# Nine held weight pieces, a combine of 32-row float32 matmuls, and the first turn of g moved to the end of its own step

### Which function is being tuned?

```python
# attention: B=4, H=8, S=768, head_dim 64; chunks of 32 see 16 left, 8 right, 8 memory keys
x = attn(q, k, v, mem_k, mem_v)            # then to [3072, 512]
h = x @ w_in                               # [3072, 2048]
P = a[0] + a[1]*h + a[2]*h*h + a[3]*h*h*h
Q = 1.0 + abs(b[0])*abs(h) + abs(b[1])*h*h
g = P / (Q + 1e-6)
x = g @ w_out                              # [3072, 512]
logits = x @ phi                           # [3072, 32], 8 experts of 4 slots
d = exp(logits - logits.max(0)); d /= d.sum(0) + 1e-9
slot_input = d.T @ x                       # [32, 512]
for e in range(8):                         # w1 [512, 1024], w2 [1024, 512] each
    slot_out[e] = maximum(slot_input[e] @ w1[e], 0) @ w2[e]
c = exp(logits - logits.max(1)); c /= c.sum(1) + 1e-9
return c @ slot_out                        # [3072, 512]
```

### Which lines change?

Buffers: pT now lies in sc, ab is one buffer for both parities, and the denominator and its inverse are computed in place in h2, so qq goes. The room holds nine early weight pieces instead of seven (loaded until step 6), and the places behind them are three in the temporaries and six in wout; the ring has 41 places for 39. ScalarE gets two waits with this: for q of the block before ahead of Abs, for g of two blocks before ahead of Square.

Order of the loop: the transposes of the first block of g of a tile stand at the end of that tile's own step, behind the scores, instead of between the first and the second w_in block of the next step; ScalarE's copy of them comes ahead of its reads of h.

Combine: before, c was split in a high and a low part, turned by 48 float32 matmuls against the identity, and multiplied as f32r matmuls of 128 rows (the four products of the parts stacked) with the slot rows, split likewise. Now c stays whole: VectorE scales it in an order in which one block of 128 columns holds 32 slot columns of four tiles, six transposes turn it, and float32 matmuls of 32 rows, four row groups in turn, each to a bank of its own, multiply it with the slot rows, which one ScalarE copy keeps.

```diff
@@ -51,15 +51,13 @@
         sc = sb("sc", [P, HP, 2, SLOTK])
-        pT = sb("pT", [P, HP * P])
         x_hi = sb("x_hi", [P, 2, KD * P], f32r)
...
         hs = sb("hs", [P, 2, 512])
-        ab = sb("ab", [P, 2, 512])
+        ab = sb("ab", [P, 512])
         h2 = sb("h2", [P, 2, 512])
         tt = sb("tt", [P, 2, 512])
-        qq = sb("qq", [P, 2, 512])
-        early = sb("early", [P, 7168])
+        early = sb("early", [P, 9216])
         wout = sb("wout", [P, FT, DM])
@@ -77,18 +75,18 @@
         xn = sc
+        pT = sc[:, :, :, :].rearrange("p a b c -> p (a b c)")
         w_raw = [x.rearrange("p (k n) -> p k n", n=512)
...
         emask, pc, bc = cst[:, o:o + 2], cst[:, o + 2:o + 6], cst[:, o + 6:o + 8]
-        c_hl = gT[:, 4:16, :].rearrange("p a (t h s) -> p (a t) h s", h=2, s=NS)
+        c_all = gT[:, 4:10, :].rearrange("p a b -> p (a b)")
         aT = gT[:, 0:4, :]
...
         so = g[:, 1, 0:512]
-        s_hi = g[:, 1, 512:1024]
         sip = g[:, 1, 1024:1536]
@@ -103,7 +101,7 @@
             "w_hi", "w_lo", "qT", "hs", "early", "g", "wout"))
-        EARLY, ATT, WF, LATE, LEFT_G, TMP = 7, 3, 16, 2, 2, 5
+        EARLY, ATT, WF, LATE, LEFT_G, TMP = 9, 3, 16, 2, 2, 3
         assert offset["x_hi"] >= in_att + ATT * QB and offset["hs"] >= in_att + (ATT + LATE) * QB
@@ -113,7 +111,7 @@
         spots += [in_tmp + QB * i for i in range(TMP)]
-        spots += [in_wout + QB * i for i in range(4)]
+        spots += [in_wout + QB * i for i in (0, 1, 2, 3, 6, 7)]
         RING = len(spots)
@@ -132,8 +130,9 @@
-        cT4 = nc.alloc_sbuf_tensor_at("cT4", [P, N, P], f32r, offset=in_wout + 16 * QUARTER)
-        s4 = nc.alloc_sbuf_tensor_at("s4", [P, DM], f32r, offset=in_wout + 16 * QUARTER + 4 * N * P)
+        cT = nc.alloc_sbuf_tensor_at("cT", [P, N // 4, P], f32, offset=in_wout + 4 * QB)
+        s_rows = nc.alloc_sbuf_tensor_at("s_rows", [P, DM], f32, offset=in_wout + 4 * QB + N * P)
+        assert N * P + 4 * DM <= 2 * QB
@@ -143,7 +142,7 @@
-        o_bank = [[at[:, 0, :], at[:, 1, :], gb[:, :]], [at[:, 2, :], sl[:, :], at[:, 0, :], at[:, 1, :], gb[:, :]]]
+        o_bank = [at[:, 0, :], at[:, 1, :], gb[:, :], at[:, 2, :], sl[:, :]]
         h_banks = [hb[:, 0:2, :], at[:, 0:2, :]]
@@ -285,7 +283,7 @@
                 load_v(n)
-                if n < 6:
+                if n < 7:
                     for i in range(2 * (n - 2), min(2 * n - 2, EARLY)):
@@ -309,8 +307,8 @@
                     sp.wait_ge(g_done, N * FC)
-                elif i == RING - 4 or i == RING - 2:
-                    sp.wait_ge(si_psum, (i - RING + 4) // 2 + 1)
+                elif RING - 6 <= i < RING and (RING - i) % 2 == 0:
+                    sp.wait_ge(si_psum, (1, 2, 4)[(i - RING + 6) // 2])
                 elif i >= RING:
@@ -496,8 +494,6 @@
                     logits(*prev2)
-                if prev:
-                    g_transposes(*prev, 0)
                 if here:
@@ -546,6 +542,8 @@
                     scores(*nxt2)
+                if here:
+                    g_transposes(*here, 0)
@@ -604,24 +602,22 @@
                     if grp:
-                        pe.wait_ge((cT_act, cT_dve)[half], N // 8)
+                        pe.wait_ge((cT_act, cT_dve)[half], 1)
                     for j in range(4):
...
             def combine_turns():
-                pe.wait_ge(comb_step, 8)
-                for j in range(N // 4):
-                    if j < 2:
-                        pe.wait_ge((hT_act, hT_dve)[j], 1)
-                    else:
-                        pe.wait_ge((cT_act, cT_dve)[j % 2], j // 2)
-                    for m in range(4):
-                        x = c_hl[:, 4 * j + m, :, :].rearrange("p a b -> p (a b)")
-                        for r in (slice(0, 2 * NS), slice(2 * NS, 4 * NS)):
-                            i = mm((gb, mb)[j % 2][r, m * P:m * P + P], x, ident[:, :], start=True, stop=True)
-                    i.then_inc(cT_psum, 1)
+                pe.wait_ge(comb_step, 7)
+                pe.wait_ge(hT_act, 1)
+                for m in range(4):
+                    i = transpose(gb[:, m * P:m * P + P], c_all[:, m * P:m * P + P])
+                i.then_inc(cT_psum, 1)
+                pe.wait_ge(hT_dve, 1)
+                for m in range(2):
+                    i = transpose(mb[:, m * P:m * P + P], c_all[:, (4 + m) * P:(5 + m) * P])
+                i.then_inc(cT_psum, 1)
@@ -646,21 +642,26 @@
                 cs = slice(HC * ch, HC * ch + HC)
-                pe.wait_ge(s4_act, ch + 1)
-                pe.wait_ge(s4_dve, 2 * ch + 2)
+                pe.wait_ge(s_kept, ch + 1)
                 if ch == 0:
                     pe.wait_ge(hT_act, 2)
-                for j in range(PAIRS):
-                    q = PAIRS * ch + (j - len(o_bank[ch]) if j >= len(o_bank[ch]) else -1)
-                    if q >= 1:
-                        pe.wait_ge((o_dve, o_act)[q % 2], q // 2 + 1)
-                        pe.wait_ge((o_act, o_dve)[q % 2], (q + 1) // 2)
-                    elif q == 0:
-                        pe.wait_ge(o_dve, 1)
+                    pe.wait_ge(cT_act, 1)
+                    pe.wait_ge(cT_dve, 1)
+                nb = len(o_bank)
+                for a in range(PAIRS // 4):
                     for m in range(2):
-                        i = mm(o_bank[ch][j % len(o_bank[ch])][:, HC * m:HC * m + HC], cT4[:, 2 * j + m, :], s4[:, cs],
-                               start=True, stop=True)
-                    i.then_inc(o_psums, 1)
+                        for r in range(4):
+                            j = 4 * a + r
+                            q = PAIRS * ch + (j - nb if j >= nb else -1)
+                            if m == 0 and q >= 0:
+                                pe.wait_ge((o_dve, o_act)[q % 2], q // 2 + 1)
+                            if m == 0 and q >= 1:
+                                pe.wait_ge((o_act, o_dve)[q % 2], (q + 1) // 2)
+                            rows = slice(NS * r, NS * r + NS)
+                            i = mm(o_bank[j % nb][:, HC * m:HC * m + HC], cT[rows, 2 * a + m, :], s_rows[rows, cs],
+                                   start=True, stop=True)
+                            if m == 1:
+                                i.then_inc(o_psums, 1)
@@ -712,19 +713,20 @@
                 need(act, poly_step, 3 * (m - 1))
-                need(act, q_done, m - 1)
                 A(hs[:, e, :], hb[:, e, :], ACT.Copy).then_inc(h_copied, 1)
-                A(ab[:, e, :], hb[:, e, :], ACT.Abs, scale=bc[:, 0:1])
+                need(act, q_done, m)
+                A(ab[:, :], hb[:, e, :], ACT.Abs, scale=bc[:, 0:1])
+                need(act, g_done, m - 1)
                 A(h2[:, e, :], hb[:, e, :], ACT.Square).then_inc(h_read, 1)
...
                 act.wait_ge(q_done, m + 1)
-                A(qq[:, e, :], qq[:, e, :], ACT.Ln, bias=cq[:, 0:1]).then_inc(ln_done, 1)
+                A(h2[:, e, :], h2[:, e, :], ACT.Ln, bias=cq[:, 0:1]).then_inc(ln_done, 1)
...
                 act.wait_ge(ln_done, m + 1)
-                A(qq[:, e, :], qq[:, e, :], ACT.Exp, scale=-1.0).then_inc(r_done, 1)
+                A(h2[:, e, :], h2[:, e, :], ACT.Exp, scale=-1.0).then_inc(r_done, 1)
@@ -785,13 +787,17 @@
                     part_copy(*prev2)
+                if prev and not drain and n != 2:
+                    gT_copy(*prev, 0)
                 if here:
...
                     part_copy(*prev2)
-                if prev:
+                if n == 2:
+                    gT_copy(*prev, 0)
+                if drain:
                     gT_copy(*prev, 0)
@@ -867,20 +873,20 @@
                 if grp:
-                    act.wait_ge(cT_psum, N // 4)
+                    act.wait_ge(cT_psum, 2)
                 A(hT[grp][:, 0:4, :].rearrange("p a b -> p (a b)"), gb[:, :], ACT.Copy).then_inc(hT_act, 1)
-                for j in range(0, N // 4, 2) if grp == 0 else ():
-                    act.wait_ge(cT_psum, j + 1)
+                if grp == 0:
+                    act.wait_ge(cT_psum, 1)
                     act.wait_ge(si_psum, FC)
-                    A(cT4[:, 4 * j:4 * j + 4, :].rearrange("p a b -> p (a b)"), gb[:, :], ACT.Copy).then_inc(cT_act, 1)
+                    A(cT[:, 0:4, :].rearrange("p a b -> p (a b)"), gb[:, :], ACT.Copy).then_inc(cT_act, 1)
             for ch in range(2):
...
                 act.wait_ge(rep_psum, ch + 1)
-                A(s4[0:64, cs], mb[0:64, cs], ACT.Copy).then_inc(s4_act, 1)
+                A(s_rows[:, cs], mb[:, cs], ACT.Copy).then_inc(s_kept, 1)
                 for j in range(1 - PAIRS * ch % 2, PAIRS, 2):
...
                     act.wait_ge(o_psums, q + 1)
-                    A(o_out(ch, j), o_bank[ch][j % len(o_bank[ch])], ACT.Copy).then_inc(o_act, 1)
+                    A(o_out(ch, j), o_bank[j % len(o_bank)], ACT.Copy).then_inc(o_act, 1)
@@ -928,7 +934,7 @@
                 dve.wait_ge(h_read, m + 1)
```

(36 more changed lines are left out.)

### What does the profiler show before the change?

How to read it: one execution, slowest core, us unless ns; L and a number is a source line. 1 busy time by engine, 2 the same in 40 slices (tenths; PEclk the granted TensorE clock), 3 DMA queues, 4 the chain that set the end, 5 groups by cost and what they waited for, 6 DMA issues and landing times.

```text
span 527.4 us, 15890 instructions
## 1 busy us (share of the span) xinstructions
PE 509.8 (97%) x6610; PEld 387.0 (73%) x6610; DVE 445.0 (84%) x828; ACT 401.3 (76%) x778; POOL 0.2 (0%) x4
## 2 busy tenths in 40 slices
PE   8899999999999999999999999999999999999983
PEld 7667877877787778778777877787787777645543
DVE  5898999999999999999999999999999999642143
ACT  1878989888988898898889888988988898512032
POOL 0000000000000000000000000000000000000000
PEclk9999999999999999999999999999999999999996
DMA  8983275335122311312131322113122227999997
GB/s 346 416 334 119 64 262 180 121 105 181 43 93 70 103 43 62 101 57 87 62 103 43 88 74 78 68 62 102 58 87 61 83 81 289 412 408 409 408 410 298
DMA packets 23400, 85.31 MB, mean 162 GB/s; under 512 B 2593, under 2 KB 2721, under 8 KB 21409
## 3 DMA queue, kind: packets, MB, share of 16 engines
q1 hardware_dynamic: 23184, 84.09, 43.6%
q10 hardware_dynamic: 144, 0.20, 0.1%
HBM read 77.99 MB, written 6.29 MB: 160 GB/s over the span
## 4 chain that ended last, share of the span: by engine, by line
PE 89%; DMA 4%; ACT 2%; SPq 1%; DVE 1%; issue 1%; ACTq 0%
PE hb L409 18%; PE hb L411 17%; PE hb L410 17%; PE gb L339 9%; PE sl L456 4%; PE at L339 4%; PE mb L433 4%; PE at L386 3%; PE at L362 3%; DMA place<-w 2%; DMA g<-w_in 2%; PE at L599 1%; PE hb L599 1%; PE mb L441 1%; PE hb L345 1%; ACT w_hi L835 1%
## 5 line engine op out<-in xcount | busy, mean ns | idle before, releaser
L409 PE MATMUL hb<-w_hi,x_hi 128*128 128x512 f32 x384 | 162.6, 423 | 1.1 <-DVE x_lo L922 1.1
L411 PE MATMUL hb<-w_hi,x_lo 128*128 128x512 f32 x384 | 151.9, 396 | 0.0
L410 PE MATMUL hb<-w_lo,x_hi 128*128 128x512 f32 x384 | 151.3, 394 | 0.0
L716 ACT ACTIVATE hs<-hb 128x512 f32<-128x512 f32 x96 | 57.2, 596 | 48.0 <-PE hb L411 46.8
L411 PEld LDWEIGHTS hb<-w_hi,x_lo 128*128 128x128 f32 x384 | 72.2, 188 | 17.8
L409 PEld LDWEIGHTS hb<-w_hi,x_hi 128*128 128x128 f32 x384 | 72.2, 188 | 15.4 <-issue 1.4
L410 PEld LDWEIGHTS hb<-w_lo,x_hi 128*128 128x128 f32 x384 | 72.5, 189 | 11.9
L931 DVE SCALAR_TENSOR_TENSOR qq<-h,few,ab 128x512 f32<-128x512 f32 x96 | 71.9, 749 | 10.6 <-ACT h L718 10.4
L936 DVE SCALAR_TENSOR_TENSOR tt<-tt,cst,hs 128x512 f32<-128x512 f32 x96 | 72.2, 752 | 3.4
L723 ACT ACTIVATE qq<-qq,few 128x512 f32<-128x512 f32 x96 | 70.2, 732 | 5.8 <-DVE qq L931 4.4
L946 DVE SCALAR_TENSOR_TENSOR g<-tt,cst,qq 128x512 f32<-128x512 f32 x96 | 71.5, 747 | 2.3 <-ACT qq L727 0.2
(11 more groups left out here) (154 smaller groups left out, 548.1 us busy)
## 6 DMA issues: line engine op xcount, KB each, us to landing
place<-w SPq DMA_DIRECT2D x60, 512.0 KB, 10.3
v_in<-v_windows SPq DMA_DIRECT2D x24, 520.0 KB, 3.8
kw<-k_windows SPq DMA_DIRECT2D x24, 512.0 KB, 4.6
qT<-q_t SPq DMA_DIRECT2D x24, 256.0 KB, 2.7
wout<-w_out_t SPq DMA_DIRECT2D x4, 1024.0 KB, 14.7
wout<-w_out SPq DMA_DIRECT2D x4, 1024.0 KB, 6.7
g<-w_in SPq DMA_DIRECT2D x3, 1024.0 KB, 10.5
out_dram<-o_c SPq DMA_DIRECT2D x6, 512.0 KB, 4.9
```

Of the source, the lines that this page charges most:

```text
L409: mm(o, x_hi[:, p, xs], w_hi[:, f, kd, :], start=kd == 0, stop=False)
L410: mm(o, x_hi[:, p, xs], w_lo[:, f, kd, :], start=False, stop=False)
L411: i = mm(o, x_lo[:, p, xs], w_hi[:, f, kd, :], start=False, stop=kd == KD - 1)
```

### How fast was the old version?

| | |
|---|---|
| median of 3 runs | 527.86 us (527.72 to 528.7) |
| the profiled execution | 529.32 us, its span 527.4 us |
| PE busy | 509.8 us (97%) |
| DVE busy | 445.0 us (84%) |
| ACT busy | 401.3 us (76%) |
| moved by DMA | 85.31 MB, mean 162 GB/s |
| chain that ended last | PE 89%, DMA 4%, ACT 2% |

### Did it help?

The edit saved 0.55% of the run time.

The changed kernel takes 525.86 us (median of 7 executions, 523.63 to 526.34) against 528.1 us before (7 executions, 527.72 to 528.85); the ratio is 0.9945, 95% interval 0.9927 to 0.9964. A second set on another chip gave 524.27 us (523.68 to 524.88) against 528.38 us, ratio 0.9924 (0.9911 to 0.9937). The change makes the kernel 0.5 to 0.8% faster.

What follows compares the result with a forecast made beforehand. The prediction took TensorE to bound the loop and the full DMA engines the stretch from 440 us to the last weight block. Its terms, 0.25 + 2.6 + 0.7 = 3.5 us saved, gave 524.4 us, range 522.0 to 527.2.

Steps and rivals of the forecast that it cites:

- The DMA term: From 440 us on, with DMA engines full: two more held pieces take 1.05 MB out, 2.6 us, all on the path.
- TensorE loses most of its combine turns: In the combine: TensorE's saved turns gain nothing, since it waits for weights there anyway.
- The loop term: Loop over 24 tiles: moved turn of g saves 0.03 us a tile, 0.7 less 0.45 at the last tile, 0.25 us.
- The term for the end: At the end: one-step copy of slot rows, perhaps a combine shorter than 5.2 us a half, stores sooner, 0.7 us.
- The rival: In the combine: 32-row matmuls run one by one, 10.6 us a half for 5.2, about 529 us; chance of slower 0.07.

### Why was the prediction right, and where its steps were wrong?

The forecast was 524.4 us, 3.5 us less than before, with a range of 522.0 to 527.2 us; the change measured 525.86 us, 2.2 us less than the 528.1 us beside it, and in a second set 524.27 us, 4.1 us less. Direction and range were right. That the sum came so near is in part luck: it left out a fall of the clock that took about 2 us from some executions, it didn't foresee that the last weight piece would land 1.3 us earlier still than its bytes explain, and it booked the saved TensorE work at nothing.

**The main cause** is a pair, not one part. The tail from 440 us on has two bounds that lay within 0.5 us of each other in the kernel before: the DMA engines, full at 408 GB/s, whose last weight piece landed at 511.1 us, and TensorE, which waited just 0.5 us for that piece. Two more early weight pieces move the DMA bound down by 2.6 us; the new combine needs six transposes (0.8 us) where the old one needed 48 turning matmuls (5.7 us). Each part was undone alone, with the moved turn of g kept. With seven pieces the kernel took 527.42 us, ratio 0.9992 (0.9978 to 1.0006); with nine pieces and the old combine 527.38 us, ratio 0.9978 (0.997 to 0.9987). The kernel before took 528.4 us beside both, and the one with both parts (and idle matmuls, which kept or found the clock at full) 524.96 us. So by the medians either part alone is worth 1.0 us and both together 3.4 us; by the ratios it is 0.4, 1.2 and 3.5 us, the last (0.9934, 0.9921 to 0.9947) clear of the sum of the first two. Each alone is held up by the other bound. In the set of 525.86 us, four of seven executions lost about 2 us of this to the clock.

**The DMA term, two pieces less of 0.524 MB at 408 GB/s, 2.6 us, all on the path.** Right in size: the last piece landed at 509.8 us with seven pieces and at 507.2 with nine, and the profiled spans were 525.1 and 522.4 us (the second with idle matmuls; both with the clock at full until the last matmul).

**"TensorE loses most of its combine turns, but it waits for weights there anyway, so that buys nothing."** This step failed. It took a wait of 0.5 us for room enough to hold the 2.6 us of the other term. In the run with nine pieces and the old combine TensorE never waited for weights behind 478 us: TensorE itself ended at 510.6 us, where it ended at 508.4 us with the new combine at full clock, and the time was 2.4 to 3.1 us longer (527.38 against 524.96 with idle matmuls and 524.27 us without). Without that saving most of the 2.6 us would have been lost.

**The loop term, 0.7 us less 0.45.** Too small. In the traces the moved turn adds 0.39 us behind the scores where it added 0.45 us between two blocks, and by the second block of the last tile 1.0 us had been won. Its first block ended 0.6 us earlier, not 0.25. With the turn put back, in the kernel with idle matmuls, the last stage was used 0.8 us later, but the time was the same (524.93 against 524.96 us), and the measurement could not have told 0.6 us from nothing.

**The term for the end, 0.7 us less, from a shorter copy of the slot rows and a combine shorter than 12 x 0.43 = 5.2 us a half.** Neither brings the stores sooner. From the end of the last weight stage to the first store of the second half it was 3.7 us before and 3.65 after (508.39 to 512.04). The one copy of the slot rows did save 0.56 us (from the start of the matmul that repeats them to the combine, 1.73 us before and 1.17 after), but the new combine finishes four banks at a time, so its first copy starts 1.2 us after its first matmul. Nor is it shorter: from its first matmul to its last copy the second half takes 6.6 us (510.13 to 516.77), against 5.2 us in the kernel before and 4.2 us (512.87 to 517.07, at full clock) with the old combine put back. Its copies come in bursts of four with waits between. The 0.43 us that the forecast multiplied stood at 516.93 us, inside the stretch at half clock of the kernel before (515.2 to 518.6 us), so the forecast priced the old combine of this half too high. A part of the 0.7 us may be had behind the first store: from there to the end of the span it was 10.3 to 10.5 us in three full-clock traces with the new combine and 10.9 us with the old one put back. Why is open.

**The rival, that the 32-row matmuls don't run side by side.** It doesn't hold. Chain of waits inside the new combine, in the kernel with seven idle matmuls:

```profile
499.37 0.21 PE at L661 x3
499.58 0.21 PE at L661 x3
499.80 0.21 PE at L661 x3
```

The full timeline has one instruction to each of four banks in each of these 0.21 us, and one of a float32 matmul's two instructions of 256 columns alone takes 0.22 us (0.44 us the pair, from the idle matmuls of 128 columns). So four 32-row matmuls go at once. The Trainium skill, in "TensorEngine Tiling (Array Packing)", section "Key Properties", says that different tiles can load weights and multiply in parallel; this trace agrees, at four row groups of 32.

**What the forecast left out: the clock.** In the profiled execution of the changed kernel's first set the granted clock was at half (1.2 for 2.4 GHz) from 503.2 to 510.0 us. TensorE had been busy 1.03 to 2.00 us of each 2 us since 494 us, with waits for weights and for banks. The last two stages took 5.9 us instead of the 4.0 us of a full-clock execution and ended at 511.4 us, the first store waited until 515.0 us, and the DMA engines, which had nothing left to do, ran at 164 and 31 GB/s from 512 to 516 us. The span was 524.5 us, against 522.3 us in an execution of the same kernel without the fall. Of twelve executions of the changed kernel four had a mean clock of 0.989, and these took 525.86 to 526.34 us; the other eight had 0.992 to 0.997 and took 523.63 to 525.54 us. With idle matmuls ahead of the stage and inside the combine, none of ten executions had such a mean clock, and they took 524.14 to 525.06 us (five of them with the turn of g put back). With those ahead of the stage alone, two of six had 0.989 or 0.990, at 526.49 and 526.86 us. So the fall costs about 2 us where it comes; whether it comes differs from one execution to the next. The kernel before has such a fall too, in its profiled execution, from 515.2 to 518.6 us, behind its last landing. What it costs there isn't shown; of 34 executions measured beside the runs the three with the lowest mean clock, 0.991, took 529.1 us on average, the others 528.3 us. The Trainium skill, in "TensorE: Matmul & The Clock Gate", "Part 1: The HAM clock gate", calls the slow phase at the start of a kernel "run-variable" for one and the same kernel. Our rows don't show that start (the clock reads 1.00 there); what they show is such a difference near the end, half clock in one execution and full in the other. That the idle matmuls inside the combine prevent it is suggested by ten executions, and not shown.

Not explained: with seven pieces the last one landed at 509.8 us, 1.3 us earlier than before. The loop's 0.6 us isn't shown to be a part of it: from 433 to 506 us the DMA engines moved the same in both kernels (375 and 376 GB/s).

### What carries over to other kernels?

When a wait in the chain is short, the engine that waits is the next bound: before a saving on one side is booked in full, add up what the other side would take without its wait, here 0.5 us of room for a gain of 2.6. Work taken off such an engine is then worth as much as the bytes taken off the other, and undoing each part alone shows it: each undo cost about 2.5 us, and each part alone gave a ratio of 0.998 or nearer to one. Before a row's duration is multiplied, read the granted clock beside it: the 0.43 us of this forecast came from a stretch at half clock. And where the engine has idle stretches near the end, look at its clock in several executions, not in one.

### What did the runs show of the hardware?

- Four float32 matmuls of 32 rows and 256 columns, each to its own bank, take about 0.43 us together, as long as one (0.21 us for one instruction of each of the four, and two instructions each).
- Four transposes cost 0.39 us behind the scores (64-row matmuls) and 0.45 us between two f32r blocks of 128 rows; by the second block of the last tile 1.0 us had been won.
- Two executions of one kernel with nearly the same TensorE activity (1.03 and 1.12 us busy of 2 us from 496 us, 1.65 of 2 us from 500 us) differed in the clock: half from 503.2 to 510.0 us in one, full in the other until after its last matmul.
- When the banks are finished matters as much as how fast: with four banks finished at a time, 12 banks took 6.6 us from the first matmul to the last copy; with one finished after the other they took 4.2 us, both at full clock.
